# The opening of an attention + two-expert-layer kernel: load order, split of weights and one product moved to another engine

## The edit

Five edits, all in the opening and the first block:

1. `ident` and `upper` are one input and one DMA (`tri`, 128 KB), ahead of `urow`; `tok` of units 1 and 2 is loaded ahead of `rk` of units 2 and 3.
2. POOL's product v times `sdiag` is eight ACT instructions of 128x48 (`opening_diagonal`), placed ahead of the state copies; PE adds it with 3 matmuls 128x128 in place of 12 of 32 columns. POOL waits for `urow` only at its second product.
3. The filling matmuls are 512 columns wide: (27, 2, 4) in place of (108, 8, 16) of 128.
4. The staging slots are 1536 columns apart, so slot 1 overlaps `rk_fourth` but not `AT_odd`. Weight chunks 1 and on are loaded once all opening scores are done (`at_mm` 8) and no longer after the last y (`y_mm` 4). ACT and DVE split chunk 0 before unit 3's y and chunk 1 ahead of the body; the body's step 0 has no split.
5. In the first block DVE does `diagonal` and `joined` of its first unit at step 0, not 1. SP's loads of units 6 and 7 stand one chunk earlier.

The diff, in the order of the file: tables, then the blocks of SP, POOL, ACT, DVE and PE.

```diff
-WARM_UP = (108, 8, 16)
+WARM_UP = (27, 2, 4)
...
-            return {1: 0, 4: 1, 8: 2, 12: 3}.get(s)
+            return {1 if post else 0: 0, 4: 1, 8: 2, 12: 3}.get(s)
-            return {1: 0, 5: 1, 9: 2, 13: 3}.get(s)
+            return {1 if post else 0: 0, 5: 1, 9: 2, 13: 3}.get(s)
...
-                return {0: 1, 1: 2, 3: 3, 5: 4, 6: 5, 8: 6, 10: 7}.get(s)
+                return {1: 2, 3: 3, 5: 4, 6: 5, 8: 6, 10: 7}.get(s)
...
+        def staged_chunk(n):
+            return stage_flat[:, n % 2 * GROUP * DM:(n % 2 + 1) * GROUP * DM]
...
+            sp.dma_start(tri[:, :, :].rearrange("p a b -> p (a b)"), tri_in).then_inc(ld_masks, 16)
             sp.dma_start(urow[:, :], urow_in.partition_broadcast(128)).then_inc(ld_urow, 16)
-            sp.dma_start(ident[:, :], ident_in).then_inc(ld_masks, 16)
-            sp.dma_start(upper[:, :], upper_in).then_inc(ld_masks, 16)
             for b in range(2, BATCH):
+                load_tok(b - 1, b - 1)
                 sp.dma_start(opening_rk(b)[0:KP].rearrange("p a b i -> p (a b i)"), rk_in[b, :, :]).then_inc(ld_late[b % 2], 16)
-                load_tok(b - 1, b - 1)
...
-            sp.wait_ge(y_mm, BATCH)
+            sp.wait_ge(at_mm, 2 * BATCH)
             load_weights(1)
             load_weights(2)
             load_weights(3)
+            next_unit(1, 2)
             load_weights(4)
-            next_unit(1, 2)
             load_weights(5)
+            next_unit(1, 3)
             load_weights(6)
-            next_unit(1, 3)
             load_weights(7)
...
-                if not state:
-                    pool.wait_ge(sdiag_done, u + 1)
-                    for par in range(2):
-                        ins = nc.gpsimd.tensor_tensor(
-                            r_t.rearrange("p (a r d) -> p a r d", r=2, d=HDIM)[:, :, par, :],
-                            tok[:, b, 2 * DM:TOKW].rearrange("p (a w) -> p a w", w=VW)[
-                                :, :, par * (VW - HDIM):par * (VW - HDIM) + HDIM],
-                            sdiag[:, par:HEADS:2].unsqueeze(2).broadcast_to([128, PAIRS, HDIM]), ALU.mult)
-                    ins.then_inc(sv_done, 1)
...
+            def opening_diagonal(b):
+                act.wait_ge(sdiag_done, b + 1)
+                act.wait_ge(ld_tok[b], 16)
+                for h in range(HEADS):
+                    ins = nc.scalar.activation(tok[:, b, h * HDIM:(h + 1) * HDIM], v_head(b, h), ACT.Copy,
+                                               scale=sdiag[:, h:h + 1])
+                ins.then_inc(sv_done, 1)
             act.wait_ge(pool_set, 2)
+            opening_diagonal(0)
             for b in range(BATCH):
                 task(0, 0, opening_out(b), "Y", b)
+                if b + 1 < BATCH:
+                    opening_diagonal(b + 1)
                 act.wait_ge(st_mm, b + 1)
...
-                if b == 3:
-                    split_chunk(0)
+                if b >= 2:
+                    split_chunk(b - 2)
...
             task(0, 0, opening_out(2), "Y", 2)
+            split_chunk(0)
             task(0, 0, opening_out(3), "Y", 3)
-            split_chunk(0)
             scale(1, 0)
+            split_chunk(1)
...
-                for n in range(3 * PAIRS):
-                    ins = mm(row_block(opening_out(b), n), tok[:, b, 32 * n:32 * (n + 1)], ident[:, :],
+                for k in range(KT):
+                    ins = mm(opening_out(b)[:, k * 128:(k + 1) * 128], tok[:, b, k * 128:(k + 1) * 128], ident[:, :],
```

More of the change, by code:

```diff
@@ L65, in bass_attention_moe_routed_moe @@
 def bass_attention_moe_routed_moe(nc, rk_in, tok_in, wT_in, urow_in, dw_in, w_gate, ew_in,
-                                  ident_in, upper_in, pcol_in, rows_in, masks_in, x2_dram, wh_dram, wl_dram, out):
+                                  tri_in, pcol_in, rows_in, masks_in, x2_dram, wh_dram, wl_dram, out):
     f32, f32r, bf16 = mybir.dt.float32, mybir.dt.float32r, mybir.dt.bfloat16
@@ L135, in bass_attention_moe_routed_moe @@
         etab = AT_odd[0:KP, 0:PAIRS, :]
-        ident = sb("ident", [128, 128])
-        upper = sb("upper", [128, 128])
+        tri = sb("tri", [128, 2, 128])
+        ident, upper = tri[:, 0, :], tri[:, 1, :]
         onesb = sb("onesb", [128, 128], bf16)
@@ L348, in scale_at, with diagonal_at, joined_at @@
             return {3: 1, 7: 2, 11: 3}.get(s)
-        def diagonal_at(s, att, moe):
+        def diagonal_at(s, att, moe, post):
             if not att:
                 return None
-            return {1: 0, 4: 1, 8: 2, 12: 3}.get(s)
-        def joined_at(s, att, moe):
+            return {1 if post else 0: 0, 4: 1, 8: 2, 12: 3}.get(s)
+        def joined_at(s, att, moe, post):
             if not att:
                 return None
-            return {1: 0, 5: 1, 9: 2, 13: 3}.get(s)
+            return {1 if post else 0: 0, 5: 1, 9: 2, 13: 3}.get(s)
         def v_head(b, h):
@@ L487, in load_weights @@
                 at, size = weight_chunk(n)
-                sp.dma_start(stage[:, n % 2, 0:size], dw_in[:, at:at + size]).then_inc(ld_stage[n % 2], 16)
+                sp.dma_start(staged_chunk(n), dw_in[:, at:at + size]).then_inc(ld_stage[n % 2], 16)
             sp.wait_ge(wt_set, 1)
@@ L609, in unit @@
                 nc.gpsimd.tensor_tensor(r_t, r_t, k_t, ALU.mult).then_inc(rk_step, 1)
+                if not state:
+                    pool.wait_ge(ld_urow, 16)
                 pool.wait_ge(rk_step, u + 1)
@@ L711, in split_chunk @@
                 act.wait_ge(ld_stage[n % 2], 16 * (n // 2 + 1))
-                copy(WH[:, at:at + size], stage[:, n % 2, 0:size]).then_inc(whi_done, 1)
+                copy(WH[:, at:at + size], staged_chunk(n)).then_inc(whi_done, 1)
             def body(c, q, att, moe, post):
@@ L871, in split_chunk @@
                 dve.wait_ge(whi_done, n + 1)
-                tt(WL[:, at:at + size], stage[:, n % 2, 0:size], WH[:, at:at + size].bitcast(f32),
+                tt(WL[:, at:at + size], staged_chunk(n), WH[:, at:at + size].bitcast(f32),
                    ALU.subtract).then_inc(wlo_done, 1)
@@ L939, in body @@
                         tt(hr[:, s % 2, :], hr[:, s % 2, :], hr[:, s % 2, :], ALU.mult).then_inc(sq_done, 1)
-                    if diagonal_at(s, att, moe) is not None:
-                        diagonal(c, diagonal_at(s, att, moe))
+                    if diagonal_at(s, att, moe, post) is not None:
+                        diagonal(c, diagonal_at(s, att, moe, post))
                     for n, kind, b in tasks_at(s, att, moe, post):
                         task(c, q, P[n % 3], kind, b)
-                    if joined_at(s, att, moe) is not None:
-                        joined(c, joined_at(s, att, moe))
+                    if joined_at(s, att, moe, post) is not None:
+                        joined(c, joined_at(s, att, moe, post))
                     scale(c, scale_at(s, att, moe))
@@ L1154, in _ @@
             opening_scale(1)
-            dve.wait_ge(ld_masks, 16 * 2)
+            dve.wait_ge(ld_masks, 16)
             opening_mask(0)
@@ L1261, in warm_up, with keep_warm @@
                     mm(bank[:, 0:128], onesb[:, :], onesb[:, :], start=True, stop=True)
+            def keep_warm(n, bank):
+                for _ in range(n):
+                    mm(bank[:, :], onesb[:, :], onesb[:, :].unsqueeze(1).broadcast_to([128, 4, 128]), start=True, stop=True)
             pe.wait_ge(ones_set, 1)
-            warm_up(WARM_UP[0], ACC[2])
+            keep_warm(WARM_UP[0], ACC[2])
             def evacuated(c, kind, b):
@@ L1331, in _ @@
             pe.wait_ge(tab, TAB_STEPS)
-            pe.wait_ge(ld_masks, 16 * 2)
+            pe.wait_ge(ld_masks, 16)
             for p in range(PAIRS):
@@ L1336, in _ @@
             opening_at_scores(1)
-            warm_up(WARM_UP[1], ACC[2])
+            keep_warm(WARM_UP[1], ACC[2])
             for b in range(BATCH):
@@ L1342, in _ @@
                 opening_state(b)
-                warm_up(WARM_UP[1], ACC[2])
+                keep_warm(WARM_UP[1], ACC[2])
                 if b + 2 < BATCH:
                     opening_at_scores(b + 2)
-                    warm_up(WARM_UP[1], ACC[2])
-            warm_up(WARM_UP[2], ACC[2])
+                    keep_warm(WARM_UP[1], ACC[2])
+            keep_warm(WARM_UP[2], ACC[2])
             pe.wait_ge(ld_const, 16 * CONSTS)
@@ L1646, in _constants @@
     masks = [((1 << bits) - 1) << shift for bits, shift in zip(LEVEL_BITS, SHIFTS)]
-    return ident, upper, pcol, rows, np.array(masks, np.uint32).view(np.int32)
+    return np.concatenate([ident, upper], 1), pcol, rows, np.array(masks, np.uint32).view(np.int32)
 def _laid_out(r, k, v, w, u, moe_w_in, moe_w_out, moe2_w_gate, moe2_w1, moe2_w2):
     import numpy as np
-    ident, upper, pcol, rows, masks = _constants()
+    tri, pcol, rows, masks = _constants()
     def units(x):
@@ L1681, in _laid_out @@
     arrays["ew"] = experts.reshape(NE * 128, EC, ECOLS).transpose(1, 0, 2).reshape(EC * NE * 128, ECOLS)
```

(4 more changed lines are left out.)

1 line of the change is left out of this document (removed).

## The program it belongs to

```python
# 1. linear attention with decay, 4 batches x 8 heads x 768 steps x 48
for t in range(S):
    cur = einsum('bhd,bhe->bhde', u * k[t], v[t])
    y[t] = einsum('bhd,bhde->bhe', r[t], state + cur)
    state = w * state + einsum('bhd,bhe->bhde', k[t], v[t])
# 2. dense layer on x = y as (3072, 384):  x = relu(x @ w_in)**2 @ w_out      (2048 hidden)
# 3. routed layer: each of 8 experts takes 384 tokens by logit order, relu(x @ w1[e]) @ w2[e]  (1024 hidden)
```

## Baseline

| | us |
|---|---|
| median of 3 runs | 821.69 (819.95 to 822.1) |
| the profiled execution, its own time | 823.27 |
| its span | 821.5 |
| PE busy | 795.6 (97% of the span) |
| DVE busy | 533.2 (65%) |
| ACT busy | 266.5 (32%) |
| POOL busy | 179.9 (22%) |
| mean granted TensorE clock | 0.979 |

### One profiled run, no edit

One profiled execution on the slowest core, in us unless ns is written; L12 is line 12 of the kernel. 1 busy time (PEld: TensorE's weight loads), 2 busy tenths in 40 slices (PEclk: granted clock), 3 DMA queues, 4 the chain that ended last, 5 costly groups with the idle time before them and its releaser, 6 DMA issues.

```text
span 821.5 us, 17308 instructions
## 1 busy us (share of the span) xinstructions
PE 795.6 (97%) x6910; PEld 670.4 (82%) x6910; DVE 533.2 (65%) x1277; ACT 266.5 (32%) x481; POOL 179.9 (22%) x177
## 2 busy tenths in 40 slices
PE   8789999999999999999999999988999999999996
PEld 7667777777777777777777788768999998999996
DVE  6578766777777776777776445565757767677321
ACT  1244323333433343334333444301122121221321
POOL 5732141222222222222220300001121221231211
PEclk9999999999999999999999999959999999999998
DMA  8745225666666666666664556327357564674850
GB/s 259 204 132 171 75 61 155 222 212 216 202 211 214 216 212 214 214 218 206 219 218 164 185 183 205 128 84 268 133 209 235 210 235 154 247 269 145 324 224 29
DMA packets 62912, 157.77 MB, mean 192 GB/s; under 512 B 8304, under 2 KB 11760, under 8 KB 62832
## 3 DMA queue, kind: packets, MB, share of 16 engines
q1 hardware_dynamic: 56304, 142.51, 51.9%
q0 software_dynamic: 3072, 9.44, 3.5%
q10 hardware_dynamic: 3456, 4.72, 1.6%
HBM read 105.26 MB, written 51.38 MB: 191 GB/s over the span
## 4 chain that ended last, share of the span: by engine, by line
PE 91%; DVE 3%; DMA 2%; POOL 1%; issue 1%; ACT 1%; SPq 0%; POOLq 0%; DVEq 0%
PE ACC L1421 25%; PE U L1408 24%; PE U L1567 12%; PE ACC L1580 12%; PE P L1479 4%; PE P L1289 3%; PE P L1306 2%; PE P L1378 2%; DMA tok<-in_tok 1%; PE P L1298 1%; PE P L1390 1%; PE P L1261 1%; PE P L1503 1%; DMA rk<-x_rows,tok 1%; PE U L1513 1%
## 5 line engine op out<-in xcount | busy, mean ns | idle before, releaser
L939 DVE TENSOR_TENSOR hr<-hr 128x512 f32<-128x512 f32 x96 | 67.7, 705 | 89.2 <-ACT hr L723 89.0
L1421 PE MATMUL ACC<-HH,WH 128*128 128x512 f32 x282 | 117.9, 418 | 0.0
L1408 PE MATMUL U<-XH,WH 128*128 128x512 f32 x288 | 114.1, 396 | 1.9 <-DVE WL L872 1.9
L1408 PE MATMUL U<-XH,WL 128*128 128x512 f32 x288 | 113.9, 396 | 0.0
L723 ACT ACTIVATE hr<-U 128x512 f32<-128x512 f32 x96 | 57.3, 597 | 174.0 <-PE U L1408 174.0
L1408 PE MATMUL U<-XL,WH 128*128 128x512 f32 x288 | 113.7, 395 | 0.0
L1421 PE MATMUL ACC<-HL,WH 128*128 128x512 f32 x282 | 112.0, 397 | 0.0
L1421 PE MATMUL ACC<-HH,WL 128*128 128x512 f32 x282 | 111.8, 396 | 0.0
L707 ACT ACTIVATE HH<-hr 128x512 fp32r<-128x512 f32 x96 | 60.7, 632 | 84.6 <-DVE hr L939 84.6
L959 DVE TENSOR_TENSOR stage<-stage 128x512 fp32r<-128x512 f32 x80 | 68.8, 861 | 23.6 <-ACT stage L707 23.1
L819 ACT ACTIVATE HH<-U 128x384 fp32r<-128x384 f32 x64 | 31.5, 492 | 146.7 <-PE U L1567 123.9
(11 more groups left out here) (210 smaller groups left out, 1430.6 us busy)
## 6 DMA issues: line engine op xcount, KB each, us to landing
stage<-in_ew SPq DMA_DIRECT2D x80, 256.0 KB, 3.5
split_high<-stage SPq DMA_DIRECT2D x80, 256.0 KB, 2.0
split_low<-stage SPq DMA_DIRECT2D x80, 256.0 KB, 2.5
WH<-split_high SPq DMA_DIRECT2D x40, 512.0 KB, 3.6
WL<-split_low SPq DMA_DIRECT2D x40, 512.0 KB, 4.5
tok<-in_tok SPq DMA_DIRECT2D x24, 640.0 KB, 7.0
rk<-in_rk SPq DMA_DIRECT2D x22, 448.0 KB, 5.9
stage<-in_dw SPq DMA_DIRECT2D x8, 768.0 KB, 4.7
```

Source lines behind the costliest of these rows:

```text
L939: tt(hr[:, s % 2, :], hr[:, s % 2, :], hr[:, s % 2, :], ALU.mult).then_inc(sq_done, 1)
L1408: ins = mm(U[s % 2][:, :], w_up((WH, WL)[a], k, s), (XH, XL)[b][:, q, k, :], start=(n == 0), stop=(n == 3 * KT - 1))
L1421: ins = mm(ACC[j][:, :], w_down((WH, WL)[a], s, j), (HH, HL)[b][:, s % HRING, :], start=(s == 0 and a == b), stop=(s == NF1 - 1 and a == 1))
```

## A guess before measuring

PE, busy 97% of the span, was taken as the bound, so gain came only from starting step 3's up earlier: 53.15 - 46.0 = 7.1 us, from profiled 823.27 to 816.2, 814.6 us on the median's scale; range 811.5 to 819.2.

## On the chip

The edit hardly moved the run time (-0.46%).

| | before | changed |
|---|---|---|
| median | 821.18 (4 runs, 819.95 to 822.1) | 817.35 (4 runs, 816.73 to 817.66) |
| ratio to before, 95% interval | | 0.9954 (0.9939 to 0.9969) |
| profiled execution, span | 823.27, 821.5 | 817.23, 815.4 |

The kernel gained 3.8 us, a little over half of the 7.1 forecast; 817.35 lies inside the range. The two profiled executions differ by 6.1 us in span, more than the medians, and only 3.1 of that lie ahead of the *last downs*, the 18 matmuls that close the dense layer (525.62 before, 522.51 now). The other 3.0 lie behind them, in the routed stage, whose instructions are the same. That stage varies by itself: the thirteen profiles of this document spend between 291.8 and 297.7 us in it, and its granted clock moves too (0.50 before, 0.67 now in the ten microseconds from 540). So I compare up to the last downs: 3.1 us earlier.

The account below looks back on a forecast made before the run.

Parts of the forecast that it names:

- the fourth up: Step 3's up in the body: forecast to start at 46.0 against 53.15, with all of that gain reaching the end.
- First up: End of the opening, behind the split of chunk 0: forecast at 31.7, 5.3 us earlier than 36.96.
- unit 4's y released by DVE near 42: Step 2 of the body: PE waits 1.8 us for DVE's additions, until 42.1, against 47.93 before.
- Later chunks ... Nothing there: Weight chunks after chunk 1 and SP's unit loads: claimed to arrive in time, costing nothing.
- the same distance to the end as before: Sign for the stretch from step 3's up to the end: claimed unchanged, so whatever that up gains, the end gains.
- My own test for being wrong: Wrong if first up isn't before 34, chunk 1's wait reaches 39, or the stretch behind step 3's up is longer.
- POOL waits for PE then: Chunk 1's split: reason given for taking its WL at 1.75 us, with POOL not running beside DVE.
- My 2.4 us for chunk 1: Load of chunk 1's 768 KB right behind unit 5's, which landed at 31.8: claimed landing at 34.2.
- V times the diagonal: Opening: eight ACT instructions take 1.6 us a unit, product 0.6 longer on the path; POOL loses 0.97 us a unit.
- The stand of 1.67 us: PE at 29.25, ahead of the last y: laid to PE's instruction stream, forecast to go as some 200 matmuls leave it.
- The clock costs twice: Rival, chance 0.17: first ups at 1.2 GHz, second fall from the wait before 42; gain about 4.2, 817.5 us.
- Chunk 1 early: Rival, chance 0.2: chunk 1 lands near 32 and PE at 40.3 sets unit 4's y; 9 us gained, 812.7.

Follow-up runs that it names:

- late splits: Changed kernel with the splits of chunks 0 and 1 back in their old places, loads as changed; also called splits late: 820.38 us, ratio 0.9986.
- the repeat: The changed kernel run once more without an edit, on the chip of the two runs before it: 818.57 us, ratio 0.9948.
- The run with a light POOL: Changed kernel with POOL's four products in chunks 1 to 5 cut to an eighth of their columns, so only its time is of use: 814.0 us.
- early scaling: Changed kernel with unit 5's rk scaled on DVE in the opening, ahead of chunk 1's split, not at step 3: 816.32 us, ratio 0.9945.
- `rk` first: Changed kernel with rk of units 2 and 3 loaded ahead of tok of units 1 and 2 again: 817.1 us, ratio 0.9937.
- chunk 1's low part at step 0: Changed kernel with DVE making chunk 1's low part behind step 0's HL and scaling unit 5's rk in the opening: 815.71 us, ratio 0.9930.
- additions at step 1: Changed kernel with unit 4's diagonal and additions on DVE back at step 1: 816.66 us, ratio 0.9939.

## Looking back

### Why the prediction came out as it did

**Right: the opening up to the fourth up.** First up forecast at 31.7, measured 31.57; unit 4's y released by DVE near 42, 41.83; the up behind it near 46.0, 45.54. The early split of chunk 0 carries it: with late splits the first up came at 33.98. But the 31.57 is partly luck: the last y ended at 28.1, not 27.0, and the low part of chunk 0 took 1.76 us where I had 2.21, because it began 0.09 us ahead of POOL. In the repeat it began 0.08 behind, and the first up came at 32.35. The time was 2.8 us above the forecast of 814.6, as only about half of the gain came; that is the next step's failure.

**Wrong: "Later chunks ... Nothing there", and the same distance to the end as before.** I followed DVE to unit 4's additions and then let it go, for in the kernel before it waited for others behind that point. Its slack there, 1.6 us at unit 5's scaling, was less than PE's new lead of 7.6. From the end of the additions at 41.77 to the end of the scaling at 54.56 DVE needed 12.8 us, PE only 10.2 from the start of that y to the end of the up at 52.00. Before, DVE had needed 10.0 us for its part (47.88 to 57.91). It was longer now for two reasons: POOL beside it, and edit 5 itself, which put HL of step 0 and the square of step 1 behind the additions, with 0.7 us of standing for ACT after them. The wait is 2.70, the fall of the clock behind it 1.6 more; 7.6 - 2.7 - 1.6 = 3.3. My own test for being wrong, a longer stretch behind the up, is what happened.

**Mis-sized: POOL beside DVE.** I took 0.45 us for chunk 0's WL and nothing for the rest, "POOL waits for PE then". Measured from 33.63 on: 0.8 for WL, 0.8 for the first square, 0.7 for HL, 1.6 for the second square, 0.8 for the scaling. The run with a light POOL shows that these are POOL's, and worth 4.2 us at the last downs. The Trainium skill's rule ("SBUF — State Buffer", the section on the two separate sides) has the port pair that DVE and POOL share locked for a whole instruction. The trace agrees with it and not with my half of it: the square that began at 50.33, behind POOL's 49.77, ended at 52.62, 0.54 us behind the second of two POOL instructions.

**Two errors of the opposite sign that cancelled.** Unit 1's `tok` landed at 4.2 + 7.7 = 11.9, not 14.0, and chunk 1 at 22.5 + 9.6 = 32.1, not 34.2; so differences between landings in the kernel before were a poor measure for another order. My 2.4 us for chunk 1 also rested on a fixed part of a load for which no row stands. Both came 2.1 us early. For chunk 1, WL and the square of its chain took 1.6 of that again, so that 41.83 agrees with 42.1 by luck.

**V times the diagonal.** Eight products took 1.91 us for my 1.6. The Trainium skill's table ("VectorE: DVE Perf Modes", the section on the TRN2 errata) gave an estimate of 1.8, which was nearer. With POOL doing it the time is the same within the spread.

**The stand of 1.67 us** went away as forecast, but my reason is not borne out, as narrow filling didn't bring it back. The cause stays open.

**The rivals.** "The clock costs twice" came nearest, 817.5 against 817.35, but by another path: there the second fall followed the wait at unit 4's y, here one at unit 5's scores. "Chunk 1 early" had its premise (32.1) and not its end, as WL and the first square took 1.6 us more than alone.

### What to carry to other kernels

When PE is moved ahead in a stage, go on through the next places where it needs each other engine, with that engine's whole work between, until a stretch where the engine idles in both; what was won is given back at the first place where the new lead exceeds that idle time (here 7.6 against 1.6 us). In these traces DVE work that reads two SBUF tensors and work on POOL do not run side by side: order them so that POOL's starts second, or fills DVE's stands. A gap on PE can cost more than its length, since the low clock may follow (1.6 and 2.7 us in two profiles behind the same wait), but its length didn't tell here whether it would. Look at the granted clock behind each gap, in more than one profile.

### What the runs showed of the hardware

- A DVE subtraction of 128x1536 took 1.75 us alone and up to 2.95 beside POOL; a 128x512 square 0.69 and up to 2.30. The per-head sum (one tensor read) kept its 0.53 to 0.55 everywhere. So did the low part of y, whose first input is in PSUM: 0.55 at 30.92 in the changed kernel, in the midst of POOL's `KW` (29.34 to 31.86). Of two engines that meet, the one that came second was the longer: POOL's `KW` 2.02 us behind DVE's WL, DVE's HL 1.40 behind POOL's `KW`.
- Gaps of PE ahead of a fall to 1.2 GHz: 1.40 us (early scaling, unit 6's scores), 2.31 (the repeat, first up), 2.37 (kernel before, unit 4's y), 2.61 (narrow filling), 2.70 in three profiles (the changed kernel twice, and `rk` first), 3.13 (product on POOL) and 3.94 (splits late). Gaps with a clock of 1.00 behind them: 1.46 (chunk 1's low part at step 0), 1.91 and 2.57 (additions at step 1), 2.18 (early scaling, unit 4's y) and 3.06 (splits late, unit 5's scores). So the length of the one gap doesn't decide. The shortest of the gaps with a fall, and the window behind it (columns as in the earlier trace rows):

```profile
74.56 1.16 PE L1302 MATMUL P<-rk 48*128 48x128 f32 x16 [1.40 <-DVE rk L934]
...
76.00:80.00 4.00, 4.00 (x12) 3.14 (x11) 3.64 (x5) 1.66 (x2) 0.00 (x0) 0.58 0.00 0
```

- Executions of one kernel spread by 4.4 to 6.1 us in sets of ten or more, while the first four of the changed kernel lay within 0.9 and six of its repeat within 3.1.
